# One turn at a shared PSUM bank moved, pair operations split into columns, and some weight splits held, in a fused attention and two-layer MLP kernel

**Trace summary.** One profiled execution on the slowest core, in us unless ns is written; L12 is line 12 of the kernel. 1 busy time (PEld: TensorE's weight loads), 2 busy tenths in 40 slices (PEclk: granted clock), 3 DMA queues, 4 the chain that ended last, 5 costly groups with the idle time before them and its releaser, 6 DMA issues.

```text
span 1165.5 us, 17483 instructions
## 1 busy us (share of the span) xinstructions
PE 1128.0 (97%) x6304; PEld 974.2 (84%) x6304; DVE 664.6 (57%) x1268; ACT 435.1 (37%) x827; POOL 324.9 (28%) x379
## 2 busy tenths in 40 slices
PE   5999999999999999999999999899999999999997
PEld 4777777777678888888888899788888888888996
DVE  4888888888857554554544588633433434334331
ACT  4777877787744332232232322111111210210211
POOL 4867676667675200000000088500000000000000
PEclk9999999999999999999999999899999999999999
DMA  6344333433234000000000023100000000000101
GB/s 133 91 97 82 73 71 83 83 72 77 53 102 133 1 1 1 1 1 1 1 1 1 2 91 109 55 1 1 12 22 1 20 15 1 26 8 1 33 1 32
DMA packets 85632, 46.18 MB, mean 40 GB/s; under 512 B 58672, under 2 KB 75056, under 8 KB 85552
## 3 DMA queue, kind: packets, MB, share of 16 engines
q1 hardware_dynamic: 85552, 45.10, 15.9%
HBM read 30.93 MB, written 4.72 MB: 31 GB/s over the span
## 4 chain that ended last, share of the span: by engine, by line
PE 88%; DVE 7%; ACT 2%; issue 2%; DMA 1%; SPq 0%; DVEq 0%; ACTq 0%
PE ps_h L938 34%; PE ps_y L955 34%; PE ps_scores L833 6%; PE ps_o L917 6%; DVE neg_max L678 4%; PE ps_pt L847 3%; PE ps_rem L804 2%; PE ps_rem L852 1%; DVE prob L694 1%; PE ps_out L967 1%; ACT expd L506 1%; ACT k_stack L486 1%; DVE thresh L684 1%; DVE row_sum L702 0%; DMA k_stack<-k_stack 0%
## 5 line engine op out<-in xcount | busy, mean ns | idle before, releaser
L938 PE MATMUL ps_h<-x_halves,w_late 128*128 128x464 f32 (+1 forms) x1440 | 320.2, 371 | 0.0
L955 PE MATMUL ps_y<-g_hi,w_late 128*128 128x464 f32 (+1 forms) x960 | 296.9, 372 | 0.0
L938 PEld LDWEIGHTS ps_h<-x_halves,w_late 128*128 128x128 f32 x1440 | 270.2, 188 | 30.9
L955 PEld LDWEIGHTS ps_y<-g_hi,w_late 128*128 128x128 f32 x960 | 181.1, 189 | 20.3
L955 PE MATMUL ps_y<-g_lo,w_late 128*128 128x464 f32 (+1 forms) x480 | 178.6, 372 | 0.0
L556 ACT ACTIVATE act_out<-ps_h 128x464 f32<-128x464 f32 (+1 forms) x80 | 44.5, 556 | 338.6 <-PE ps_h L938 338.6
L722 DVE TENSOR_TENSOR act_out<-ps_h,act_out 128x464 f32<-128x464 f32 (+1 forms) x80 | 51.0, 638 | 154.8 <-ACT act_out L556 154.8
L728 DVE CAST g_hi<-act_out 128x464 fp32r<-128x464 f32 (+1 forms) x160 | 76.6, 479 | 100.3 <-PE ps_y L955 96.7
L376 POOL TENSOR_SCALAR prob<-prob,row_inv 128x576 f32<-128x576 f32 x144 | 106.2, 749 | 84.6 <-DVE row_inv L707 81.0
L731 DVE TENSOR_TENSOR g_lo<-act_out,g_hi 128x464 fp32r<-128x464 f32 (+1 forms) x160 | 125.7, 785 | 5.5
L549 ACT ACTIVATE act_out<-ps_h,neg_one 128x464 f32<-128x464 f32 (+1 forms) x80 | 51.7, 646 | 201.0 <-PE ps_h L938 201.0
(11 more groups left out here) (79 smaller groups left out, 1402.1 us busy)
## 6 DMA issues: line engine op xcount, KB each, us to landing
k_stack<-k_stack SPq DMA_DIRECT2D x32, 288.0 KB, 3.9
w_raw<-in_moe_w_in_dram SPq DMA_DIRECT2D x24, 256.0 KB, 2.8
w_raw<-in_moe_w_out_dram SPq DMA_DIRECT2D x24, 256.0 KB, 3.0
qk_raw<-in_q_dram SPq DMA_DIRECT2D x15, 288.0 KB, 3.9
qk_raw<-in_k_dram SPq DMA_DIRECT2D x15, 288.0 KB, 4.7
v_keys<-in_v_dram SPq DMA_DIRECT2D x32, 128.0 KB, 2.3
out_dram<-out_rows_sb SPq DMA_DIRECT2D x16, 232.0 KB
w_raw_late<-in_moe_w_in_dram SPq DMA_DIRECT2D x8, 256.0 KB, 5.1
```

The costliest lines, as they stand in the source:

```text
L938: last = nc.tensor.matmul(ps_h[:, c % 2, 0:width], w_in_block(w, c, kt), x_halves[:, x, kt, 0:width], start=kt == 0 and (w, x) == (0, 0), ...
L955: last = nc.tensor.matmul(ps_y[:, j, 0:width], w_out_block(w, c, j), (g_hi, g_lo)[g][:, c % 2, 0:width], start=c == 0 and (w, g) == (0, 0) ...
```

**Old kernel.**

| | before |
|---|---|
| time, median of 3 runs | 1167.0 us |
| the profiled execution: its time, its span | 1167.33 us, 1165.5 us |
| TensorE matmul busy | 1128.0 us (97%) |
| VectorE busy | 664.6 us (57%) |
| ScalarE busy | 435.1 us (37%) |
| GpSimd busy | 324.9 us (28%) |
| chain that ended last, by engine | PE 88%, DVE 7%, ACT 2%, issue 2%, DMA 1% |

**Task.**

```python
scores = scale * np.matmul(q, k.transpose(0, 1, 3, 2))
thresh = np.max(scores, axis=-1, keepdims=True) - tau
scores = np.where(scores >= thresh, scores, -1000000000.0)
attn = np.exp(scores - np.max(scores, axis=-1, keepdims=True))
attn = attn / (np.sum(attn, axis=-1, keepdims=True) + 1e-09)
x = np.matmul(attn, v)           # reordered to (2304, 512)
h = x @ w_in;  g = np.where(h >= 1, h, np.where(h <= -1, 0.0, (h + 1) ** 2 / 4));  x = g @ w_out
h = x @ w2_in; x = (h - np.tanh(h)) @ w2_out
```

**Change tried.** In each attention step TensorE's first visit to the shared bank goes from behind both score tiles and the attend matmuls to between the two score tiles. ScalarE copies that bank ahead of the exponents, and the `ps_o` copy goes behind the `ps_pt` copies. VectorE's threshold, guard and inversion, which took two columns in one operation, take one column each, with a semaphore count for each, and GpSimd waits for one tile's inverse sums instead of two. In the second layer's weight splits, GpSimd waits ahead of chunk 11 until the second layer's first x is split.

```diff
+    LAST_SPLITS = 11
...
-        tau_two = sb(ctx, "tau_two", [P, 2])
-        tiny_two = sb(ctx, "tiny_two", [P, 2])
+        tau_eff = sb(ctx, "tau_eff", [P, 1])
...
         def _(pool):
             def normalise(b, t):
                 n = TPB * b + t
-                if t % 2 == 0:
-                    wait_apart(pool, inv_done, n + 2, pool_passed)
+                wait_apart(pool, inv_done, n + 1, pool_passed)
...
                         pool.wait_ge(chunk_done, NC * (NT - 1) + c + 1)
+                        if c == LAST_SPLITS:
+
+                            pool.wait_ge(x_ready, KD * NT + KD)
...
         ScalarE:
             def step(b, j):
                 t0 = 2 * j - LEAD
+                visit(b, [t for t in (t0 - 6, t0 - 5) if t % TPP == 8 and tile_lives(b, t)], t0)
                 for t in (t0, t0 + 1):
                     if tile_lives(b, t):
                         exponent(b, t)
+                for t in (t0 - 4, t0 - 3):
+                    if tile_lives(b, t):
+                        copy_main(b, t)
                 for t in (t0, t0 + 1):
                     u = t // TPP - 1
                     if pair_lives(b, u) and t % TPP in (2, 7):
                         copy_o(b, u, (2, 7).index(t % TPP))
-                visit(b, [t for t in (t0 - 6, t0 - 5) if t % TPP == 8 and tile_lives(b, t)], t0)
-                for t in (t0 - 4, t0 - 3):
-                    if tile_lives(b, t):
-                        copy_main(b, t)
                 visit(b, [t for t in (t0 - 4, t0 - 3) if t % TPP in (1, 3, 5, 7)
                           and tile_lives(b, t)], t0 + 1)
...
         VectorE:
             def threshold(b, t):
-                n, at = TPB * b + t, slice(t % 4, t % 4 + 2)
-                dve.wait_ge(max_done, n + 2)
-                nc.vector.scalar_tensor_tensor(thresh[:, at], neg_max[:, at], -1.0, tau_two[:],
-                                               ALU.mult, ALU.subtract).then_inc(thresh_done, 2)
+                n, at = TPB * b + t, slice(t % 4, t % 4 + 1)
+                dve.wait_ge(max_done, n + 1)
+                nc.vector.scalar_tensor_tensor(thresh[:, at], neg_max[:, at], -1.0, tau_eff[:],
+                                               ALU.mult, ALU.subtract).then_inc(thresh_done, 1)
...
-            def invert_sums(b, t):
-                n, at = TPB * b + t, slice(t % 4, t % 4 + 2)
-                dve.wait_ge(mask_done, n + 2)
-                nc.vector.tensor_tensor(row_sum[:, at], row_sum[:, at], tiny_two[:],
-                                        ALU.add).then_inc(inv_done, 1)
-                dve.wait_ge(inv_done, n + 1)
-                if positive(n - 2):
-                    dve.wait_ge(norm_done, n - 2)
+            def guard_sum(b, t):
+                n, at = TPB * b + t, slice(t % 4, t % 4 + 1)
+                dve.wait_ge(mask_done, n + 1)
+                nc.vector.tensor_scalar(row_sum[:, at], row_sum[:, at], 1e-9, None,
+                                        ALU.add).then_inc(guard_done, 1)
+
+            def invert_sum(b, t):
+                n, at = TPB * b + t, slice(t % 4, t % 4 + 1)
+                dve.wait_ge(guard_done, n + 1)
+                if positive(n - 3):
+                    dve.wait_ge(norm_done, n - 3)
                 nc.vector.reciprocal(row_inv[:, at], row_sum[:, at]).then_inc(inv_done, 1)
...
                     row_max(b, t0)
                     row_max(b, t0 + 1)
                     threshold(b, t0)
+                    threshold(b, t0 + 1)
                     mask(b, t0)
                     mask(b, t0 + 1)
-                    invert_sums(b, t0)
+                    guard_sum(b, t0)
+                    guard_sum(b, t0 + 1)
+                    invert_sum(b, t0)
+                    invert_sum(b, t0 + 1)
...
         TensorE:
             def step(b, j):
                 t0 = 2 * j - LEAD
-                for t in (t0, t0 + 1):
-                    if tile_lives(b, t):
-                        scores(b, t)
+                if tile_lives(b, t0):
+                    scores(b, t0)
+                visit(b, [t for t in (t0 - 6, t0 - 5) if t % TPP == 8 and tile_lives(b, t)], t0)
+                if tile_lives(b, t0):
+                    scores(b, t0 + 1)
                 for t in (t0, t0 + 1):
                     attend(b, t)
-                visit(b, [t for t in (t0 - 6, t0 - 5) if t % TPP == 8 and tile_lives(b, t)], t0)
                 for t in (t0 - 4, t0 - 3):
                     if tile_lives(b, t):
                         turn_main(b, t)
```

More of the change, by code:

```diff
@@ L143, in fused_attention_mlps @@
         mask_done = sem("mask_done")
+        guard_done = sem("guard_done")
         inv_done = sem("inv_done")
@@ L588, in _ @@
                 first_high(x)
-            act.wait_ge(tau_steps, 4)
+            act.wait_ge(tau_steps, 3)
             for y in range(8):
@@ L653, in _ @@
             nc.vector.memset(half_col[:], 0.5)
-            nc.vector.memset(tiny_two[:], 1e-9)
             dve.wait_ge(tau_loaded, 16)
@@ L659, in _ @@
             dve.wait_ge(tau_steps, 1)
-            for two in range(2):
-                nc.vector.tensor_tensor(tau_two[:, two:two + 1], tau_col[:], tau_big[:],
-                                        ALU.add).then_inc(tau_steps, 1)
+            nc.vector.tensor_tensor(tau_eff[:], tau_col[:], tau_big[:], ALU.add).then_inc(
+                tau_steps, 1)
             nc.vector.tensor_scalar(q_scale[:], tau_col[:], 0.0, SCALE, ALU.is_ge,
                                     ALU.mult).then_inc(tau_steps, 1)
-            dve.wait_ge(tau_steps, 4)
+            dve.wait_ge(tau_steps, 3)
             for x in range(4):
```

**Effect.** Slower: a run takes 1.5% more time than it did.

The kernel after the change takes 1183.86 us (median of 4 runs, 1183.78 to 1187.0), against 1167.09 us for the kernel before on the same chip: a ratio of 1.0148, 95% interval 1.0129 to 1.0166. It is 16.8 us slower. The profiled execution took 1187.0 us, with a span of 1185.2 us; it is about 3 us longer than the median, so spans of the two traces differ by somewhat more than the times do.

A forecast was written before the change was run, and what follows sets the result against it. The prediction took TensorE to bound the kernel in attention and summed 1167 + 18 (attention) - 8 (the layers' turn) = 1177 us, range 1160 to 1190; faster 0.25, within 0.2% 0.05, slower 0.70.

The forecast's parts named there:

- attention term: In attention, 3.5 to 4 us added against 1.5 us removed, over eight periods of nine steps: +18 us.
- The new wait: In attention, a step's first turn waits for ScalarE's copies of the shared bank: +3.5 to 4 us per nine steps.
- The old wait: In attention, the second turn's wait at the shared bank for ScalarE's k_stack copy, removed: perhaps 1.5 us per nine steps.
- The layers' turn: At the second layer's start, held GpSimd splits save 5.5 us of TensorE waiting and some 2.5 us of slow clock: -8 us.
- The one-column operations: On VectorE in attention, counted as zero because VectorE has slack while TensorE waits.
- The way to the other side: In attention, ScalarE drains the bank early enough that the new wait only equals the old: 1159 us; faster given 0.25.

**Why the direction was right and the attention term too small.**

**The main cause.** The forecast was 10 us more, to 1177 us; the kernel took 16.8 us more, 1183.9 us. It is slower because TensorE's first turn of a step was moved so close behind the second turn of the step before that the PSUM bank they share is not yet emptied. In the trace after the change, first turns wait for ScalarE's copies of that bank for 16.0 us out of 200 us of attention, where the kernel before lost 4.4 us to the bank; TensorE bounds this stage (195.1 of 200 us busy before), so its idle time is lost time. With the reordering of TensorE's and ScalarE's steps alone the kernel took 1199.9 us. With the whole change, but the second turn and its copies made ahead of eight other turns, so that the bank has longer to be drained, it took 1149.7 us; with the whole change, but the first turn four score matmuls later, and ScalarE's new order kept, 1155.7 us. In both the waits for the bank are gone from the trace. The first of them keeps the turn between the two score tiles, so it is not the place between the tiles that costs but the time that the bank is given.

The Trainium skill, "PSUM — Partial Sum Buffer", section "PSUM bank collisions raise a hardware error", says that accesses to PSUM are to be guarded by semaphores by bank and quadrant, or more simply by bank, and not by address. The kernel's waits keep that rule by bank; no run here tried what happens without them.

**The new wait: right.** The prediction put the drain at 1.3 us against about 0.8 us of TensorE work, some 0.5 us idle in seven steps of nine and more beside the `ps_o` copy, 3.5 to 4 us in nine steps. In the trace after, the waits for the bank come to 16.0 / 200 x 42.63 = 3.4 us in nine steps, in eight steps of nine, singly 0.3 to 0.65 us. That is just under the low end of the forecast.

**The old wait: the term that was mis-sized.** The prediction took 1.5 us per nine steps as recovered: the one wait seen (0.9 us), and 0.6 us more without a row. But all of TensorE's idle time before was 4.9 / 200 x 38.8 = 0.95 us in nine steps, of which 0.85 us were the wait seen. No more waiting than that could go. A sum over a longer stretch, which the stages give in one row, would have bounded it. (The chain does leave TensorE a second time in these nine steps, from 175.8 to 178.6 us, which the prediction overlooked; but the turn at 178.62 us that ends it had stood still for 0.05 us only.)

**What was not counted.** TensorE idles 4.06 us in nine steps after the change and 0.95 us before, 3.1 us more; nine steps grew by 3.86 us. Of the idle time, 0.6 us are a wait that the prediction did not have, for VectorE's mask: 2.9 us in 200 us, and none before. The remaining 0.8 us are busy time, most likely from runs of matmuls cut in two: eight score matmuls in one run took 1.30 us, split around a turn 0.78 us and 0.78 us, and a turn after a pause 0.47 us instead of 0.41 us. These ends are modelled, so the split of the 3.86 us into waiting and refilling is rough; their sum is not. Over the attention stage the prediction had +18 us. Measured it is 16.8 + 8.35 = about 25 us, taking from its own run what the held splits give. The two traces, whose difference is about 3 us larger, show where it arises, counted by VectorE's mask operations, one for each score tile: the kernel after is 6.2 us behind when two pairs are done, 30.7 us when only the last pair is left, and 27.8 us at the last mask. So nine steps cost 3.8 us where 2.25 us were forecast, over thirteen pairs; the first two pairs cost more, and the last gives 2.9 us back.

**The layers' turn: right.** The prediction gave -8 us, 5.5 us of waiting and 2.5 us of slow clock. With the held splits alone the kernel took 1159.2 us, 8.35 us less. Before, TensorE stood idle for 5.25 us, and its granted clock was 0.50, the lower level of 1.2 GHz, from 742 to 746 us, and 0.72 on average in the 4 us behind; after, it has no such pause and stays at 1.00, the level of 2.4 GHz.

**The one-column operations: counted as zero, and slightly better than that.** Alone they took the kernel to 1165.4 us, 2.2 us less. The prediction's ground was that VectorE has slack while TensorE waits. At one place in the last pair it has none: before, TensorE waits there 2.34 us for VectorE's mask, and then has a granted clock of 0.57 from 318 to 322 us; with the one-column operations alone it waits 1.30 us, and the clock stays at 1.00. One addition ahead of it, shown at the end of this text, takes 1.19 us before and 0.15 us in its new form, and VectorE works almost without a pause from there to the mask; the wait is shorter by as much, 1.04 us. That this addition is the cause is read from the timelines, not tested. In the whole change the wait there is 1.29 us, which fits the time that the last pair gives back.

The three parts alone add up to +32.4 - 2.2 - 8.35 = +21.9 us, and together they make +16.8 us, so some 5 us appear only in combination; the runs of the reordering alone spread over 5 us, so that figure is rough. With the reordering alone nine steps took 43.05 us and TensorE waited 8.4 us (18 times, between 60 and 320 us) for VectorE's mask; with the whole change 42.63 us and 4.3 us (6 times). That fits one-column operations shortening VectorE's part when the second tile's maximum is late; no run was made to test it, so it stays an argument.

**The way to the other side** that the prediction named, the drain ending early enough for only the turn's gain to be left (1159 us), did not happen with this order, but it describes what the two orders that give the bank more time did: 1155.7 us and 1149.7 us.

**What to carry to other kernels.**

When a step is moved toward the one that fills the same buffer, count the work left on the bottleneck engine between the two against the time from the first write to the end of the last copy; here about 0.8 us of work stood against 1.3 us, and four score matmuls more, 0.57 us, were enough. The waiting that a moved step can end is bounded by the idle time that the bottleneck engine has now, which one row of stages shows (0.95 us in nine steps here); the order that drained the bank early gained 1.3 us, so busy time can move too. A change of several parts is judged part by part: here 8 us of gain were hidden under some 25 us of loss.

**What the runs showed of the hardware.**

While GpSimd splits weights, some of VectorE's operations are slowed and others not, by where their operands lie. From the timeline of the kernel after, in GpSimd's last chunk ahead of the hold and in the chunk behind it:

```profile
747.50 1.16 DVE L732 CAST g_hi<-act_out 128x448 fp32r<-128x448 f32 x1
...
748.70 1.60 DVE L735 TENSOR_TENSOR g_lo<-act_out,g_hi 128x448 fp32r<-128x448 f32 x1
...
749.77 1.68 POOL L420 TENSOR_TENSOR w_late<-w_raw,w_late 128x512 fp32r<-128x512 f32 x1
...
750.34 0.62 DVE L719 TENSOR_SCALAR mid<-ps_h 128x448 f32<-128x448 f32 x1
...
752.36 0.39 DVE L732 CAST g_hi<-act_out 128x448 fp32r<-128x448 f32 x1
752.79 0.62 DVE L735 TENSOR_TENSOR g_lo<-act_out,g_hi 128x448 fp32r<-128x448 f32 x1
```

The cast from SBUF goes from 0.39 us to 1.16 us and the subtraction of two SBUF operands from 0.62 us to 1.60 us, while the operation that reads PSUM takes 0.62 us right beside GpSimd's subtraction (it takes the same 0.62 us at 755.21, with GpSimd idle).

The same shows in the guard of the row sums, which the change rewrote. Before, it adds two SBUF operands; after, one SBUF operand and a constant. In the last pair of the kernel before, beside GpSimd's subtraction:

```profile
312.63 2.33 POOL L437 TENSOR_TENSOR x_halves<-xy,x_halves 128x464 fp32r<-128x464 f32 x2
313.79 1.19 DVE L702 TENSOR_TENSOR row_sum<-row_sum,tiny_two 128x2 f32<-128x2 f32 x1
```

With the one-column operations alone, beside the same subtraction:

```profile
314.62 2.32 POOL L437 TENSOR_TENSOR x_halves<-xy,x_halves 128x464 fp32r<-128x464 f32 x2
315.54 0.27 DVE L700 TENSOR_SCALAR row_sum<-row_sum 128x1 f32<-128x1 f32 x2
```

Over the whole kernel the addition of two operands took 0.16 to 1.19 us, the one with a constant 0.14 to 0.16 us (two of them in the row above). Each of the 20 additions of the kernel before that took over 0.2 us ended within 0.02 us of the end of a GpSimd operation beside it. The threshold, which has one column after but still two SBUF operands, still takes up to 1.56 us with the one-column operations alone. So it is the form of the operation, and not its single column, that keeps the guard from being slowed.

By the Trainium skill, "GPSIMD Engine Reference", section "1. Specifications", GpSimd's SBUF interfaces are shared with VectorE, with contention for instructions that have two SBUF inputs or run in a two-port mode. For two SBUF inputs this case's trace agrees, with the numbers above; in which mode the cast ran, no view shows.
